# Keys turned through DRAM and VectorE, and a chunk's output and key-value product placed directly ahead of the next chunk's scores

**Profile.** One profiled execution on the slowest core, in us unless ns is written; L12 is line 12 of the kernel. 1 busy time (PEld: TensorE's weight loads), 2 busy tenths in 40 slices (PEclk: granted clock), 3 DMA queues, 4 the chain that ended last, 5 costly groups with the idle time before them and its releaser, 6 DMA issues.

```text
span 665.6 us, 13264 instructions
## 1 busy us (share of the span) xinstructions
PE 655.0 (98%) x5104; PEld 634.2 (95%) x5104; DVE 397.6 (60%) x582; ACT 243.4 (37%) x508; POOL 144.7 (22%) x135
## 2 busy tenths in 40 slices
PE   7999999999999999999999999999999999999997
PEld 6889999999999999999999999999999999999997
DVE  7968756418645724755552541312986866866866
ACT  2765434214233322333342231211443533533533
POOL 7632332401322332112251234170020000000000
PEclk8999999999999999999999999999999999999999
DMA  7794433415124331523333354020023204200202
GB/s 173 185 251 141 100 79 73 136 37 166 38 66 111 87 85 50 154 61 79 77 95 82 107 226 152 36 101 0 2 72 143 71 1 143 72 0 1 72 1 71
DMA packets 83180, 59.84 MB, mean 90 GB/s; under 512 B 33360, under 2 KB 77904, under 8 KB 83120
## 3 DMA queue, kind: packets, MB, share of 16 engines
q1 hardware_dynamic: 82208, 55.86, 29.5%
q0 software_dynamic: 912, 3.16, 1.5%
HBM read 41.30 MB, written 17.69 MB: 89 GB/s over the span
## 4 chain that ended last, share of the span: by engine, by line
PE 95%; DVE 2%; ACT 1%; issue 1%; SPq 0%; DMA 0%; POOL 0%; DVEq 0%; ACTq 0%; POOLq 0%
PE bank L561 83%; PE bank L581 4%; PE bank L611 3%; PE bank L600 2%; PE bank L618 2%; PE bank L590 2%; SPq L309 0%; DMA f_raw<-in_f_t 0%; DVE attn L1092 0%; DVE p_sb L1074 0%; DVE conv_acc L1345 0%; PE bank L661 0%; DVE w_tok_l L1127 0%; ACT h_h L929 0%; ACT w_tok_h L855 0%
## 5 line engine op out<-in xcount | busy, mean ns | idle before, releaser
L1231 DVE SCALAR_TENSOR_TENSOR h_l<-bank,h_h 128x384 fp32r<-128x384 f32 x96 | 52.4, 550 | 167.6 <-ACT h_h L952 167.2
L952 ACT ACTIVATE h_h<-bank 128x384 fp32r<-128x384 f32 x96 | 47.2, 492 | 188.8 <-PE bank L561 188.8
L561 PE MATMUL bank<-h_h,w_ch_h 128*128 128x384 f32 x288 | 100.3, 348 | 0.0
L561 PE MATMUL bank<-h_h,w_ch_l 128*128 128x384 f32 x288 | 96.5, 335 | 0.0
L561 PE MATMUL bank<-u_h,w_ch_l 128*128 128x384 f32 x288 | 96.4, 335 | 0.0
L561 PE MATMUL bank<-u_h,w_ch_h 128*128 128x384 f32 x288 | 96.2, 334 | 0.0
L561 PE MATMUL bank<-u_l,w_ch_h 128*128 128x384 f32 x288 | 96.2, 334 | 0.0
L500 POOL TENSOR_TENSOR q_sc<-q_raw,p_sb 128x512 f32<-128x512 f32 x24 | 32.0, 1333 | 170.4 <-DVE p_sb L1074 151.1
L561 PE MATMUL bank<-h_l,w_ch_h 128*128 128x384 f32 x288 | 65.4, 334 | 0.0
L1345 DVE SCALAR_TENSOR_TENSOR conv_acc<-h_sb,conv_sb,conv_acc 128x768 f32<-128x768 f32 x62 | 63.8, 1029 | 2.2
L561 PE MATMUL bank<-w_out_h,g_h 128*128 128x384 f32 x192 | 64.2, 335 | 0.1
(11 more groups left out here) (125 smaller groups left out, 1194.6 us busy)
## 6 DMA issues: line engine op xcount, KB each, us to landing
f_raw<-in_f_t SPq DMA_DIRECT2D x48, 96.0 KB, 3.0
q_raw<-in_q_t SPq DMA_DIRECT2D x48, 96.0 KB, 2.6
k_raw<-in_k_t SPq DMA_DIRECT2D x48, 96.0 KB, 2.7
v_nat<-in_v_rows SPq DMA_DIRECT2D x24, 192.0 KB, 2.8
stage<-in_moe_w_ch SPq DMA_DIRECT2D x6, 768.0 KB, 4.7
z_scratch_h<-stage SPq DMA_DIRECT2D x24, 192.0 KB, 2.2
z_scratch_l<-z_out SPq DMA_DIRECT2D x24, 192.0 KB, 1.9
z_h<-z_scratch_h SPq DMA_DIRECT2D x4, 1152.0 KB, 5.6
```

The source lines that it names most:

```text
L561: mm = pe.matmul(dst, stationary(a), moving(c), start=start and n == 0, stop=stop and n == len(parts_) - 1, **kw)
L952: act.activation(h2_hl[0][n % 2][:, :], mix[3 + n % 2][:, 0:HALF], ACT.Relu).then_inc(h2_hi, 1)
L1231: dve.scalar_tensor_tensor(h2_hl[1][n % 2][:, :], mix[3 + n % 2][:, 0:HALF], 0.0, h2_hl[0][n % 2][:, :].bitcast(F32), ALU.max, ALU.subtrac ...
```

**Timings so far.**

| | before |
|---|---|
| time, median of 3 runs | 671.1 us (669.98 to 671.15) |
| profiled execution: own time, span | 667.32 us, 665.6 us |
| TensorE (PE) busy | 655.0 us, 98% of the span |
| VectorE (DVE) busy | 397.6 us, 60% |
| ScalarE (ACT) busy | 243.4 us, 37% |
| GpSimd (POOL) busy | 144.7 us, 22% |
| 16 DMA engines, mean | 90 GB/s, 83180 packets |
| chain of waits, by engine | PE 95%, DVE 2%, ACT 1%, issue 1% |
| chain of waits, by line | L561 83%, L581 4%, L611 3%, L600 2%, L618 2%, L590 2% |

**Task.**

```python
f = 1.0 / (1.0 + np.exp(-f_logit))
state = np.zeros((B, H, D, D), dtype=np.float32)
for t in range(S):
    state = f[:, :, t, :, None] * state + np.einsum('bhd,bhe->bhde', k[:, :, t], v[:, :, t])
    y[:, :, t] = np.einsum('bhd,bhde->bhe', q[:, :, t], state)
x = np.ascontiguousarray(y.transpose(0, 2, 1, 3)).reshape(B, S, H * D)
# mixing of tokens and channels
h = np.maximum(x.transpose(0, 2, 1) @ w_tok1, 0.0) @ w_tok2
u = x + h.transpose(0, 2, 1)
z = u + np.maximum(u @ w_ch1, 0.0) @ w_ch2
# gated block
h = np.maximum(z @ w_in, 0.0)
out = h * sigmoid(conv3_over_tokens(h, conv_w)) @ w_out
```

**Patch.** For batches 1 to 3 TensorE no longer turns the keys. The scaled keys are stored to a scratch tensor in DRAM and read back cut in blocks of 32 x 32 with the blocks at their turned places, by four transfers a chunk; VectorE then transposes within the blocks (turn_k, step 3c+5), in place of ScalarE's copy. The output and the key-value product of a chunk move from step 3c+5 to step 3c+6, where they stand directly ahead of the next chunk's scores (the last chunk's output stays at 3c+5). The output goes to the bank that the turned keys had; the key-value product goes to unused columns of that bank and of a bank of the mixing, so VectorE's state update has two parts, and TensorE waits for the state before the first channel product of the next step. ScalarE copies the output only after the state update. The decays of chunk 4 move one step later. The attention of batch 0 keeps its transposes and its order.

```diff
@@ -60,6 +60,7 @@
     z_dram = [nc.dram_tensor(f"z_scratch_{x}", (B, DM, S), F32).ap() for x in "hl"]
     y_dram = nc.dram_tensor("y_scratch", (S, DM), F32).ap()
+    k_dram = [nc.dram_tensor(f"k_scratch{i}", (P, NPR * P), F32).ap() for i in range(2)]
     x_dram = nc.dram_tensor("x_scratch", (S, DM), F32).ap()
     ctx = ExitStack()
@@ -127,6 +128,7 @@
         inv_p = sb("inv_p", [P, NPR, P], F32, chunked)
         q_sc = [sb(f"q_sc{i}", [P, NPR, P], F32, chunked) for i in range(2)]
         k_row = sb("k_row", [P, NPR, P], F32, chunked)
+        k_cut_sb = [sb(f"k_cut_sb{i}", [P, NPR * P], F32, chunked) for i in range(2)]
         chunked.close()
         recur = ExitStack()
@@ -179,6 +181,7 @@
         blocks_set = sem("blocks_set")
         k_scaled, q_scaled = sem("k_scaled"), sem("q_scaled")
         kr_t, k_rows = sem("kr_t"), sem("k_rows")
+        k_stored, k_cut = sem("k_stored"), [sem(f"k_cut{i}") for i in range(2)]
         scores, masked = sem("scores"), sem("masked")
         kv_done, state_sum, states = sem("kv_done"), sem("state_sum"), sem("states")
         y_done = sem("y_done")
@@ -244,14 +247,18 @@
         SLOTS = [[] for _ in range(NIT)]
+        OUT_SLOT = [3 * c + 6 if c + 1 < NCH else 3 * c + 5 for c in range(NCH)]
         for c in range(NCH):
-            SLOTS[3 * c + 3] += [("scores", c), ("turned", c)]
-            SLOTS[3 * c + 5] += [("kv", c), ("out", c)]
+            SLOTS[OUT_SLOT[c]] += [("out", c), ("kv", c)]
         for c in range(NCH):
-            SLOTS[3 * c].append(("decays", c))
-            SLOTS[3 * c + 1].append(("ends", c))
-            if c + 1 < NCH:
-                SLOTS[3 * c + 6].append(("blocks", c))
+            SLOTS[3 * c + 3].append(("scores", c))
+        for c in range(NKV):
+            SLOTS[3 * c + 5].append(("turn_k", c))
+            SLOTS[OUT_SLOT[c] + 1].append(("blocks", c))
+        for c in range(NCH):
+            late = int(3 * c == FC)
+            SLOTS[3 * c + late].append(("decays", c))
+            SLOTS[3 * c + 1 + late].append(("ends", c))
         VERDICT = (("judge_p", 0), ("judge_y", 0), ("count", 0), ("flag", 0))
         for n, stage_ in zip((NIT - 4, NIT - 3, NIT - 2, NIT - 1), VERDICT):
             SLOTS[n].append(stage_)
@@ -289,17 +296,40 @@
             return t.rearrange("p (c s) -> p c s", c=HCH)
+        def cut_of_k(c, i):
+
+            src = k_dram[c % 2].rearrange("(j d) (p i t) -> i d p j t", d=BL, i=NBL, t=BL)[i]
+            return k_cut_sb[c % 2][i * BL:(i + 1) * BL, :].rearrange("d (p j t) -> d p j t", j=NBL, t=BL), src
+
+        def cuts_of_k(b, c):
+
+            before = (NKV + 1 - c % 2) // 2
+            return 16 * NBL * (before * (b - 1) + c // 2 + 1)
+
         def edges_of(b):
             if is_first(b):
                 return [t[:, :].rearrange("p (a t) -> p a t", a=NPR) for t in mix[3:5]]
             return starts, ends
-        def kv_bank(b):
-            return mix[2] if is_first(b) else at0
+        def kv_parts(b, c):
+
+            if is_first(b):
+                return [(mix[2], 0, slice(0, NPR))]
+            return [(mix[3 + (OUT_SLOT[c] + 1) % 2], HALF, slice(2, NPR)), (at0, DM, slice(0, 2))]
+
+        def kv_part(bank_, at, pairs):
+            return bank_[:, at:at + (pairs.stop - pairs.start) * D].rearrange("p (a d) -> p a d", d=D)
+
+        def states_by(b, c):
+
+            return c if is_first(b) else NKV * (2 * b - 1) + 2 * c
+
+        def sums_by(b, c):
+            return c if is_first(b) else (NKV - 1) * (2 * b - 1) + 2 * c
         def y_bank(b, c):
-            return mix[c % 2] if is_first(b) else at1
+            return mix[c % 2] if is_first(b) else at0
         @block.sync
         def _(sp):
@@ -321,8 +351,9 @@
                     wait(sp, kr_t, c - 2)
                 else:
                     wait(sp, scores, NCH * b + c - 1)
-                    sp.sem_inc(passed, 1)
-                    wait(sp, kr_t, NKV * b + max(c - 1, 0))
+                    if isinstance(b, int) and c < 2:
+                        sp.sem_inc(passed, 1)
+                        wait(sp, kr_t, NKV)
                 sp.sem_inc(passed, 1)
                 half_loads(k_t, k_of(b, c), k_here, b, c)
@@ -334,12 +365,17 @@
             def chunk_loads(b, c):
                 f_load(b, c)
                 k_load(b, c)
-                if c > 2:
-                    x_load(b, c - 3)
+                behind = c > 1 or c == 1 and not isinstance(b, int)
+                if behind:
+                    k_store(b, c - 1)
                 q_load(b, c)
+                if behind:
+                    k_cut_load(b, c - 1)
                 values_load(b, c)
                 if c > 1:
                     x_store(b, c - 2)
+                if c > 2:
+                    x_load(b, c - 3)
             def last_of_x(b):
                 z_store(b - 1, 0)
@@ -353,6 +389,9 @@
                 at = slice(c * P, (c + 1) * P)
                 wait(sp, y_done, NCH * b + c - 1)
                 sp.sem_inc(passed, 1)
+                if not is_first(b):
+                    wait(sp, kv_done, NKV * b + max(c - 1, 0))
+                    sp.sem_inc(passed, 1)
                 sp.dma_start(v_nat[c % 2][:, :], v_rows[b, at, :]).then_inc(v_here[c % 2], 16)
             def x_store(b, c):
@@ -368,6 +407,21 @@
                 for i in range(NBL):
                     to, src = cut_of_x(x_dram, c, i)
                     sp.dma_start(to, src).then_inc(x_cut[c], 16)
+
+            def k_store(b, c):
+                wait(sp, k_scaled, NCH * b + c + 1)
+                sp.sem_inc(passed, 1)
+                sp.dma_start(k_dram[c % 2], k_of(b, c)[:, :, :].rearrange("r p t -> r (p t)")).then_inc(k_stored, 16)
+
+            def k_cut_load(b, c):
+                m = NKV * (b - 1) + c
+                wait(sp, k_rows, NKV * b + max(c - 1, 0))
+                sp.sem_inc(passed, 1)
+                wait(sp, k_stored, 16 * (m + 1))
+                sp.sem_inc(passed, 1)
+                for i in range(NBL):
+                    to, src = cut_of_k(c, i)
+                    sp.dma_start(to, src).then_inc(k_cut[c % 2], 16)
             def weight_load(n):
                 wait(sp, (even_lo, odd_lo)[n % 2], n // 2)
@@ -419,7 +473,11 @@
             values_load(1, 0)
             weight_load(3)
             chunk_loads(1, 1)
-            for n in range(4, EARLY_PIECES):
+            for n in (4, 5):
+                weight_load(n)
+            k_store(1, 0)
+            k_cut_load(1, 0)
+            for n in range(6, EARLY_PIECES):
                 weight_load(n)
             for c in range(2, NCH):
                 chunk_loads(1, c)
@@ -572,8 +630,6 @@
                     wait(pe, q_scaled, g + 1)
                     if is_first(b):
                         wait(pe, masked, 2 * c)
-                    else:
-                        wait(pe, x_kept, g)
                     for p in range(NPR):
                         for h, dst in enumerate((at1, at2)):
@@ -581,11 +637,8 @@
                             mm = pe.matmul(dst[:, p * P:(p + 1) * P], k[rows, p, :], q[rows, p, :],
                                            start=True, stop=True)
                     mm.then_inc(scores, 1)
-                if what == "turned" and c + 1 < NCH:
-                    if is_first(b):
-                        wait(pe, k_rows, c)
-                    else:
-                        wait(pe, states, NKV * b + c)
+                if what == "turned" and c + 1 < NCH and is_first(b):
+                    wait(pe, k_rows, c)
                     for p in range(NPR):
                         mm = pe.transpose(at0[:, p * P:(p + 1) * P], k_of(b, c)[:, p, :], ident[:, :])
                     mm.then_inc(kr_t, 1)
@@ -594,11 +647,16 @@
                     wait(pe, k_rows, NKV * b + c + 1)
                     if is_first(b):
                         wait(pe, states, c)
-                    for i in range(H):
-                        p, h = divmod(i, 2)
-                        rows = slice(h * HP, (h + 1) * HP)
-                        mm = pe.matmul(kv_bank(b)[rows, p * D:(p + 1) * D], k_row[:, p, rows],
-                                       v_nat[c % 2][:, i * D:(i + 1) * D], start=True, stop=True)
+                    else:
+                        wait(pe, h2_lo, NIT * (b - 1) + OUT_SLOT[c])
+                    for part in kv_parts(b, c):
+                        dst = kv_part(*part)
+                        for i in range(2 * part[2].start, 2 * part[2].stop):
+                            p, h = divmod(i, 2)
+                            rows = slice(h * HP, (h + 1) * HP)
+                            mm = pe.matmul(dst[rows, p - part[2].start, :], k_row[:, p, rows],
+                                           v_nat[c % 2][:, i * D:(i + 1) * D], start=is_first(b), stop=True,
+                                           skip_group_check=True)
                     mm.then_inc(kv_done, 1)
                 if what == "out":
```

(31 more changed lines are left out.)

**Predicted.** TensorE was taken to bound the mixing of batches 0 to 2; 6.2 us for transposes and 2.8 for interruptions made 9.0 us off the path, with 0.5 us left for bubbles, giving 662.6 us, range 659.5 to 667.5.

**After the run.** Change in run time: +1.3%.

The changed kernel takes 677.84 us (median of four runs, 676.29 to 679.26) beside 671.11 us before (four runs, 669.98 to 671.15): the ratio is 1.0129, 95% interval 1.0096 to 1.0163. It is slower. The profiled execution has a span of 677.5 us at a mean granted clock of 0.982, against 665.6 us at 0.997. The two spans differ by 11.9 us and the medians by 6.7, and later runs tell why: the kernel before took 666.7 to 667.8 us in those with a mean clock of 0.997 to 1.0, as its profiled execution did (667.3), and 670.0 to 672.2 us in those with 0.989 to 0.992, where the clock was low for longer at the start. Lines 561, 581, 590, 600, 611, 618 and 1231 of the kernel before are lines 619 (large products), 637 (scores), 643 (transposes), 657 (key-value product), 672 and 679 (output) and 1302 (the low part h_l) here.

A forecast was written before the change was run, and what follows sets the result against it.

The forecast's parts named there:

- TensorE bounds the mixing: Mixing of batches 0 to 2: TensorE carries 95% of the span by the chain of waits, nothing but matmuls back to back.
- The transposes taken out: TensorE, four transposes a chunk removed: 0.41 us each chunk, 15 chunks in three batches, 6.2 us saved.
- One interruption of the large matmuls less: TensorE, attention's small matmuls interrupt the large ones once a chunk, not twice: 0.19 us each, 15 times, 2.8 us saved.
- VectorE's longer burst: VectorE, each chunk: low part ready some 10.2 us after the step's attention begins, TensorE reaching its use at 10.8.
- bubbles in single steps: Allowance of 0.5 us for single steps and batch 0, where a weight load stands behind the keys' trip through DRAM.
- forecast gain: TensorE's path in batches 0 to 2: removed transposes and merged interruptions together take 9.0 us off.
- A slower kernel: VectorE's burst ends about 1.5 us later than estimated; TensorE waits some 0.9 us in 15 chunks: 675 us; slower 0.05.
- The trip of the first chunk's keys: Batch 0: a weight load now stands behind the keys' trip through DRAM; covered by the 0.5 us for bubbles.

**Why the prediction was wrong.**

The forecast was 662.6 us (659.5 to 667.5) with 0.91 for faster; the kernel takes 677.8 us, slower by 1.3%. **The main cause is a wait that the change gives TensorE once in each of three batches.** In step 12 of the channel mixing VectorE's program has the residual of the first half ahead of the attention's state update. The residual needs sums that TensorE completes only behind that step's attention, and TensorE may not begin step 13 before the state update, since half of the key-value product lies in the bank that step 13 writes. TensorE stood still for 3.4 to 3.6 us three times, 10.6 us in all, and behind two of these gaps ran at half clock, which cost 2.8 and 2.7 us more. With the state update put ahead of the residual, and nothing else changed, the kernel took 660.2 us, and the waits and the low clock in the mixing were gone. With only such a wait added to the kernel before, that kernel took 681.8 us against 670.2, and its three mixing stretches 350.1 us against 337.0.

What the forecast said, point by point:

- TensorE bounds the mixing, with its matmuls back to back: right, and that is why each new gap counted in full.
- The transposes taken out save 0.41 us a chunk, 6.2 us: right in size. Four transposes put back behind the scores cost 5.5 us by the times at like clocks and 5.6 by the traces, 0.39 us a chunk. Put ahead of the scores they cost 0.59. The distance from one chunk's scores to the next was 13.49 us before and is 12.85 in the changed kernel, 0.64 less, where 0.60 was forecast.
- One interruption of the large matmuls less saves 0.19 us a chunk, 2.8 us: slightly low. 0.64 less 0.39 leaves 0.25 us, 3.7 us in all. This is a difference of two measurements; no run took the merging alone away. Splitting the group in another way (output alone, key-value product with the scores) cost 0.38 us a chunk, so the price of an interruption depends on what stands at its edges.
- VectorE's longer burst (state, masks and decay scans in one) ends some 10.2 us after the step's attention begins, and TensorE needs the low part behind it at 10.8: this holds in an ordinary chunk, with more room. In the kernel with the state update ahead the group began at 192.8, the low part was ready at 202.1 (9.3 us) and was used at 203.5 (10.7 us).
- 0.5 us is enough for bubbles in single steps. **This is the step that failed.** The burst was followed in an ordinary chunk only. The new wait of TensorE for the state, which the diff shows, is nowhere in the forecast and was not followed through step 12, the one step in which VectorE has the residual ahead of the attention. The bubbles there were 10.6 us, and the clock behind them 5.5, so 16.1 us stood against 9.0 us of forecast gain.
- A slower kernel would come from waits of 0.9 us in each of 15 chunks: wrong in form. It is three waits of 3.5 us, not fifteen short ones, and no ordinary chunk waits.
- The trip of the first chunk's keys, feared for its place in the queue, did cost: TensorE lost 1.1 us in batch 0, since a weight load behind that trip kept ScalarE. With the weight pieces worked on one step later that wait was gone, and the mixing of batch 0 took 110.5 us and not 111.7.
- Not foreseen: ScalarE stopped for 2.6 us at the jump back of its loop over batches 1 and 2, which cost TensorE 1.3 us in batch 2. With the loop written out it was gone.

The sum for the profiled executions, 665.6 and 677.5 us: 15 chunks give 9.6 us (15 x 0.64); the three waits take 10.6, the clock behind them 5.5, the first chunk's keys 1.1, ScalarE's stop 1.3. That is +8.9 against +9.5 measured over the mixing; 0.6 us stay open. The other 2.5 us lie ahead of the mixing, where the half clock lasted 10.2 us and not 3.4. That needs no cause in the change: the kernel before, run often, took from 666.7 us at a mean clock of 1.0 to 672.2 at 0.99.

The gains of the forecast were there. With VectorE's order put right, the weight pieces one step later and ScalarE's loop written out, the kernel took 657.5 us in the one run at a mean clock of 1.0 and about 661.8 in the others at 0.99, at either clock some 9.5 us less than the kernel before.

That the wait cannot simply be dropped is told by the Trainium skill, "PSUM — Partial Sum Buffer", section "PSUM bank collisions raise a hardware error": a matmul must not write a bank while VectorE reads or writes the same partitions of it, whatever the columns. No run here tried it. What had to move was VectorE's work, and that was one call in its program.

**What to carry to other kernels.**

When a change adds a wait to the busiest engine, follow that wait through every step in which the engine waited for has other work ahead, above all the one step of the loop that is different; an average chunk shows nothing of it. Two engines that wait for each other in turn cost more than either wait looks like in the program's text, and the gap can be paid twice: once as idle time, and again by the half clock behind it. Where a gain is spread over many chunks and the loss sits in one step, the waits by engine of the new trace show it in one line, and the remedy is the order of the work, not the change.

**What the runs showed of the hardware.**

- **Short gaps cost clock, and how much is not fixed.** Gaps of 2.0 to 2.7 us between matmul records in an otherwise full stream were followed by 3.4 us at half clock each time (seven of seven, in three kernels), gaps of 3.4 to 3.6 us once by nothing and twice by 6.8 us. Gaps of 0.8 to 1.2 us in the mixing were followed by no half clock. "TensorE: Matmul & The Clock Gate" of the Trainium skill, section "Why this matters for your kernels", warns that idle gaps between bursts of matmuls bring the clock down; nine of the ten gaps of 2 us or more agree, the first of the changed kernel (3.4 us) does not.
- **The start varies by itself.** In the profiled executions of these kernels the clock was at half, in the first 28 us, for 0, 3.4, 10.2 or 13.7 us, and the kernel before ran in 666.7 to 672.2 us. Differences under 4 us were read from the traces' mixing stretches for that reason, not from the medians.
- **Four fp32 transposes cost TensorE 0.59 us ahead of K=48 matmuls and 0.39 us behind them:** the 54 large float32r matmuls that follow take 9.37 us in the chain of waits behind the transposes, and 9.57 behind the scores.
- **A loop's jump back stopped ScalarE for 2.6 us in the changed kernels,** and in the kernel before, with almost the same loop, it showed no stop (its next copy began at 264.62, in the trace, right behind the one before). That it belongs to the loop was shown by writing it out. In all eight changed kernels with the loop a packet of the instruction queue begins 0.9 us after the stop begins; with the loop written out none lies there, and in the kernel before the last two ahead of that copy came 3 us earlier (261.46 and 261.63). So the stop goes with a load of code; why the one loop needs it there and the other does not stays open.
